# Attention, MLP and top-2 mixture in one kernel: w_in in eight loads, first low parts by GpSimd, one copy earlier

### What is the reference?

```python
# q, k, v: (4, 8, 576, 64); heads 0-3: window of 32, heads 4-7: window of 128, every 4th key
scores = where(masks, q @ k.T / 8, -1e9)
attn = exp(scores - max);  attn = attn / (sum(attn) + 1e-9)
x = (attn @ v) -> (2304, 512)
h = x @ w_in                        # (2304, 512) @ (512, 2048)
y = (h * cos(h)) @ w_out            # (2304, 2048) @ (2048, 512)
logits = y @ w_gate + noise * log1p(exp(y @ w_noise))      # 8 experts
out = sum over the top 2 experts of weight * relu(y @ w1[e]) @ w2[e]
```

### Which lines change?

It has three parts.

1. w_in comes in eight loads of 128 x 1024 (512 KB). Load j holds the chunks 2j and 2j+1 and is issued in SP's step 2j+4, behind the values; it waits until the two chunks of load j-3 are split. `w_raw` is twice as large and lies in the place of `x_hi` and `x_lo`. So `bf_raw` moves behind `identb` in the place of `g_hi`, and ScalarE waits for 15 splits before it writes the first high part of x, GpSimd for 16 before the first low part.
2. The low parts of the first tile's inputs are made by GpSimd (`low_x_first`) behind `normalise` in its steps 20 to 23, and no longer by VectorE.
3. VectorE's `copy_o(22)` moves from between `fine(0, 1)` and `gates(0, 1)` to the place ahead of `whole(0, 1)`.

```diff
-        w_raw = at(y_at, "w_raw", [P, TB, WCH])
+        W_AT = 4
+        w_raw = at(x2_at, "w_raw", [P, TB, 2, WCH])
+        assert TB * 2 * WCH <= 2 * DC * TT
...
-            def load_w(n):
-
-                if n >= TB:
-                    sp.wait_ge(wlo_done, n - TB + 1)
-                d, cols = w_chunk(n)
-                sp.dma_start(w_raw[:, n % TB, :], w_in_v[:, d, cols]).then_inc(w_loaded[n % TB], 16)
+            def load_w(j):
+
+                if j >= TB:
+                    sp.wait_ge(wlo_done, 2 * (j - TB) + 2)
+                d, cols = w_chunk(2 * j)
+                sp.dma_start(w_raw[:, j % TB], w_in_v[:, d, cols.start:cols.start + 2 * WCH]
+                             ).then_inc(w_loaded[j % TB], 16)
...
-                if 0 <= s - 5 < CHUNKS:
-                    load_w(s - 5)
+                if s % 2 == 0 and 0 <= s - W_AT < CHUNKS:
+                    load_w((s - W_AT) // 2)
...
             def round_w(n):
-                act.wait_ge(w_loaded[n % TB], 16 * (n // TB + 1))
+                j = n // 2
+                act.wait_ge(w_loaded[j % TB], 16 * (j // TB + 1))
...
                 if s == STEPS - DC:
                     act.wait_ge(o_evac, NT)
+                    act.wait_ge(wlo_done, CHUNKS - 1)
...
-                if s > STEPS - DC:
-                    split_x(0, (s - STEPS + DC - 1,))
             most(STEPS - 1)
...
-            split_x(0, (DC - 1,))
             over_sums(STEPS - 1)
...
             copy_prob(STEPS - 1)
+            copy_o(STEPS - 2)
             whole(0, 1)
             coarse(0, 1)
             fine(0, 1)
-            copy_o(STEPS - 2)
             gates(0, 1)
...
+            def low_x_first(d):
+                if d == 0:
+                    pool.wait_ge(wlo_done, CHUNKS)
+                pool.wait_ge(xhi_done, d + 1)
+                nc.gpsimd.tensor_tensor(x2[1][:, d, :], xT[:, d, 0:TT], x2[0][:, d, :], ALU.subtract
+                                        ).then_inc(xlo_done, 1)
...
                 if 0 <= s - 4 < CHUNKS:
                     split_w(s - 4)
+                if STEPS - DC <= s < STEPS:
+                    low_x_first(s - STEPS + DC)
```

More of the change, by code:

```diff
@@ L183, in program @@
         y_sb = sb("y_sb", [P, TB, DM])
-        y_at = nc.sbuf_base - 4 * TB * DM
         wo_raw = y_sb[:, 0:2, :]
@@ L270, in program @@
         assert PAIRS * (KW + S) + 3 * DM + 2 * H * TQ <= WE
-        bf_raw = at(x2_at, "bf_raw", [P, 2 * P + 3 * TK])
         mask = at(g2_at, "mask", [TQ, 3, 2 * TK], BF16)
         identb = at(g2_at + 12 * TK, "identb", [P, P], BF16)
+        bf_raw = at(g2_at + 12 * TK + 2 * P, "bf_raw", [P, 2 * P + 3 * TK])
+        assert 12 * TK + 2 * P + 4 * (2 * P + 3 * TK) <= 16 * TT
         WCH = F1 // 4
         CHUNKS = DC * F1 // WCH
-        w_raw = at(y_at, "w_raw", [P, TB, WCH])
+        W_AT = 4
+        w_raw = at(x2_at, "w_raw", [P, TB, 2, WCH])
+        assert TB * 2 * WCH <= 2 * DC * TT
         zero = table
@@ L769, in round_w @@
             def round_w(n):
-                act.wait_ge(w_loaded[n % TB], 16 * (n // TB + 1))
+                j = n // 2
+                act.wait_ge(w_loaded[j % TB], 16 * (j // TB + 1))
                 d, cols = w_chunk(n)
-                nc.scalar.activation(win[0][:, d, cols], w_raw[:, n % TB, :], ACT.Copy).then_inc(whi_done, 1)
+                nc.scalar.activation(win[0][:, d, cols], w_raw[:, j % TB, n % 2, :], ACT.Copy
+                                     ).then_inc(whi_done, 1)
             def round_wo(f):
@@ L1447, in split_w @@
                 d, cols = w_chunk(n)
-                nc.gpsimd.tensor_tensor(win[1][:, d, cols], w_raw[:, n % TB, :], win[0][:, d, cols],
+                nc.gpsimd.tensor_tensor(win[1][:, d, cols], w_raw[:, n // 2 % TB, n % 2, :], win[0][:, d, cols],
                                         ALU.subtract).then_inc(wlo_done, 1)
```

### What does the profiler show before the change?

One profiled execution on the slowest core, in us unless ns is written; L12 is line 12 of the kernel. 1 busy time (PEld: TensorE's weight loads), 2 busy tenths in 40 slices (PEclk: granted clock), 3 DMA queues, 4 the chain that ended last, 5 costly groups with the idle time before them and its releaser, 6 DMA issues. The chain is left out here.

```text
span 1072.5 us, 20660 instructions
## 1 busy us (share of the span) xinstructions
PE 1036.7 (97%) x5935; PEld 889.1 (83%) x5936; DVE 592.4 (55%) x1181; ACT 470.7 (44%) x1068; POOL 371.0 (35%) x403
## 2 busy tenths in 40 slices
PE   6988899999999999999999999999999999999997
PEld 5767799889989989899888878888888888888885
DVE  4877966677586586675886744333333323434222
ACT  4878545454544534543556323333243323333221
POOL 1766466222122222121231333333333433335322
PEclk9999999999999999999999999999999999999999
DMA  8877712000000000005006343434232343321211
GB/s 180 197 188 181 232 60 59 31 1 1 29 0 29 0 0 29 0 0 187 1 20 226 117 154 138 140 116 169 93 147 93 139 151 132 137 64 59 64 61 63
DMA packets 99288, 98.85 MB, mean 92 GB/s; under 512 B 70221, under 2 KB 70701, under 8 KB 99248
## 3 DMA queue, kind: packets, MB, share of 16 engines
q1 hardware_dynamic: 87872, 67.01, 21.0%
q0 software_dynamic: 9760, 30.94, 8.2%
q10 hardware_dynamic: 1616, 0.39, 0.2%
HBM read 79.44 MB, written 19.92 MB: 93 GB/s over the span
## 5 line engine op out<-in xcount | busy, mean ns | idle before, releaser
L1468 POOL TENSOR_TENSOR g_lo<-gate,g_hi 128x384 fp32r<-128x384 f32 x95 | 97.4, 1025 | 304.8 <-ACT g_hi L852 304.8
L146 PE MATMUL ps<-x_hi,w_lo 128*128 128x384 f32 x384 | 133.1, 346 | 1.0 <-DVE gate L1032 0.7
L894 ACT ACTIVATE h_hi<-ps 128x512 fp32r<-128x512 f32 x80 | 43.5, 595 | 202.2 <-PE ps L661 202.2
L146 PE MATMUL ps<-w_hi,h_lo 128*128 (+1 forms) x320 | 129.2, 404 | 2.9 <-DVE h_lo L1237 1.7
L146 PE MATMUL ps<-w_hi,xe_lo 128*128 (+1 forms) x320 | 129.4, 404 | 0.5 <-DVE w_lo L1217 0.5
L147 PE MATMUL ps<-x_lo,w_hi 128*128 128x384 f32 x384 | 129.6, 337 | 0.0
L148 PE MATMUL ps<-x_hi,w_hi 128*128 128x384 f32 x384 | 129.3, 337 | 0.0
L1248 DVE SCALAR_TENSOR_TENSOR res<-ps,table,acc 128x512 f32<-128x512 f32 x37 | 27.8, 750 | 177.9 <-DMA acc<-out,early_i 91.0
L147 PE MATMUL ps<-w_lo,h_hi 128*128 (+1 forms) x320 | 125.9, 394 | 0.0
L148 PE MATMUL ps<-w_hi,xe_hi 128*128 (+1 forms) x320 | 125.5, 392 | 0.0
L148 PE MATMUL ps<-w_hi,h_hi 128*128 (+1 forms) x320 | 125.0, 391 | 0.0
(11 more groups left out here) (197 smaller groups left out, 2093.0 us busy)
## 6 DMA issues: line engine op xcount, KB each, us to landing
xT<-in_w SPq DMA_DIRECT2D x32, 1024.0 KB, 5.3
out<-table SPq DMA_DIRECT2D x18, 256.0 KB, 3.3
y_rows<-y_sb SPq DMA_DIRECT2D x6, 768.0 KB, 3.5
w_raw<-in_w_in SPq DMA_DIRECT2D x16, 256.0 KB, 3.8
y_sb<-in_w_out SPq DMA_DIRECT2D x16, 256.0 KB, 2.6
q_raw<-in_q SPq DMA_DIRECT2D x40, 96.0 KB, 3.1
v_raw<-in_v SPq DMA_DIRECT2D x28, 128.0 KB, 2.9
k_raw<-in_k SPq DMA_DIRECT2D x37, 96.0 KB, 3.2
```

The source lines that it names most:

```text
L146: nc.tensor.matmul(psum, s_lo, m_hi, start=start, stop=False)
L894: nc.scalar.activation(h2[0][:, 4 * i:4 * i + 4, :], eT[:, 4 * i:4 * i + 4, :], ACT.Copy).then_inc(h_hi, 1)
L1468: nc.gpsimd.tensor_tensor(g2[1][:, f % 2, :], gate[:, f % 2, :], g2[0][:, f % 2, :], ALU.subtract).then_inc(glo_done, 1)
```

### What were the times without the change?

| what | us |
|---|---|
| median of 3 runs (1073.31 to 1075.35) | 1074.34 |
| the profiled execution | 1074.26 |
| its span, first to last instruction | 1072.5 |
| TensorE busy in the span | 1036.7 (97%) |
| VectorE busy | 592.4 (55%) |
| ScalarE busy | 470.7 (44%) |
| GpSimd busy | 371.0 (35%) |
| start of `first(0, 3)` | 132.79 |

### What did the forecast say?

TensorE is full in the MLP, so time can only come from attention and the handover: 4.5 (loads) + 1.9 (low parts) + 0.9 (handover) = 7.3 us, 1074.26 to 1067.0 us; range 1065.2 to 1071.2.

### Faster or slower?

Faster: a run takes 0.51% less time than it did.

The changed kernel takes 1070.03 us in the median of 7 runs (1065.31 to 1072.38), the kernel before 1074.34 (7 runs, 1073.31 to 1077.84): a ratio of 0.9949, 95% interval 0.9928 to 0.9971. By the medians the gain is 4.3 and 4.7 us, by the ratios 5.5 and 4.5, not the 7.3 forecast (the second interval allows 2.7 to 6.2 us, the first reaches 7.7); the time lies inside the range.

The account below looks back on a forecast made before the run.

Parts of the forecast that it names:

- floor of 4.23 us: Attention's loop: one step takes 4.23 us, read from copy_prob(3) to (8), which w_in doesn't touch.
- accounts of 5.34 and 1.86 us too many: Attention: copy_prob(8) to (18) 5.34 us over the loop's period, from late w_in and the cast; (18) to (20) 1.86, from VectorE's subtractions.
- SP's own issues: SP's queue in attention: about 0.5 us an issue; eight fewer by step 22 end its last k issue at 95.6 us.
- the slack: Rows of k in attention: 0.7 us to spare at SP's step 22, 1 to 3 in the steps before.
- rival A: SP's rows of q and k become the last to come; 3 us stay, 1070.0 us; chance 0.18.
- the clock at 118 us: TensorE at 1.2 GHz from 117.9 to 121.3 us; its idle time shrinks, the clock may stay up; hardly counts.
- rival E: GpSimd becomes the bound in attention's last steps: its subtraction delays normalise by 1.02 us in three steps; 1070.1 us; chance 0.04.
- the handover: copy_prob(20) to first(0, 3): 0.5 us reaching gates(0,1) plus 0.4 for TensorE, 0.9 us, bounds 0 and 1.9.
- The unreadable point: Handover: whether VectorE's sums wait for normalise(22), so normalise(23) ends at +9.3 or +9.7; it took +9.7.
- Rival C: VectorE gets ahead of the last normalise: whole(0,0) ends near +8.3, up to 1 us more gained, 1066.0; chance 0.10.
- B: Half the effect: 512 KB land in over 6 us, later loads late again, 2 us less, 1069.0; chance 0.06.
- D: Slower than before: each 512 KB load holds up the rows queued behind it; 1082 at 1 us further; chance 0.03.

Follow-up runs that it names:

- e0_after: The changed kernel measured and profiled a second time, against the kernel before: 1069.32 us (6 runs), ratio 0.9958.
- e1_loads_only: Kernel before with only w_in in eight loads; low parts by VectorE and copy_o(22) as before: 1072.33 us (12 runs), ratio 0.9981 to the kernel before.
- e3_copy_back: Changed kernel with copy_o(22) put back behind fine(0, 1): 1068.78 us (6 runs).
- e4_two_small: Changed kernel with each 512 KB load of w_in made as two of 256 KB at the same place: 1069.51 us (10 runs), ratio 0.9962 to the kernel before.
- e7_act_queue: Changed kernel with the eight w_in loads issued by ScalarE instead of SP: 1066.95 us (6 runs), ratio 0.9940 to the kernel before.
- e10_cast_act: Changed kernel with w_in loads on ScalarE's queue, values one SP step later, and the bfc cast by ScalarE: 1066.67 us, ratio 0.9923 to the kernel before.
- e11_twice: Changed kernel with each 512 KB load made a second time into a place nobody reads, 4 MB more: 1080.30 us (4 runs), ratio 1.0063 to the kernel before.
- e8_v_later: Changed kernel with the values loaded one SP step later: 1067.75 us (6 runs), ratio 0.9943 to the kernel before.
- e2_low_only: Kernel before with only the four low parts moved to GpSimd: 1071.84 us (12 runs), ratio 0.9976 to the kernel before.

### Why was the prediction right, and where its size was off?

**The direction and the range** held: the time lies between 1065.2 and 1071.2. Of the 7.3 us came 4.3 to 5.5.

**Period and excess.** The floor of 4.23 us and the accounts of 5.34 and 1.86 us too many held. Where nothing comes late the period is 4.19 to 4.26 in every kernel run, and the cast cost 0.67 (0.8 assumed).

**Part 1, mis-sized: 4.5 forecast, 3.51 and 2.01 in the two traces, 1.7 to 2.0 (at most 3.5) by itself.** The landing of 512 KB was estimated well, 4.8 against 5.0 us, and ScalarE's wait went, from 11.5 to 0.5 and, in `e0_after`, 1.3. The step that failed is "SP's own issues": it priced SP by 0.52 us for each issue and let eight issues fewer put k of step 22 at 95.6 us. SP's step 19 started at 82.83 us, as before; two small loads instead of one didn't move it, another queue for them didn't, 4 MB more did by 9.8 us, and 2.6 MB fewer by 1.1 to 4.0, depending on the execution that it is set against. The last load of w_in was issued at 82.35 us and not near 79.2; the last k issue of step 22 ended at 97.90 and not at 95.6. That SP is paced more by the bytes ahead of it than by the number of its issues fits all of this; how the bytes reach SP is not shown. Its longer issues, which the prediction had seen, stayed when ten chunks were left out. (The row at 98.82 was no sign of them: 0.96 us there is two issues of the usual 0.48.) So the slack was not 0.7 to 3 us but about none, and rival A, at 0.18 the likeliest of the others, came true in part: k late once by 1.2 us in one trace, five times by 3.4 us in all in another.

**A late row costs more than itself.** Neither the forecast nor rival A had this: with waits for k of 1.85 to 2.54 us the clock went to the 1.2 GHz level for 3.4 to 6.8 us, and the step lost 3.2 to 4.8 us, in `e1_loads_only`, `e3_copy_back`, `e4_two_small`, `e7_act_queue` and `e10_cast_act`. It may be why executions of the changed kernel spread from 1065.3 to 1072.4; that is not shown, for neither of its two profiled executions (1068.81 and 1068.32 us) has such a stretch.

**The clock in the first 27 us**, +1.25 us in the profiled execution, was in no term. The prediction looked at the clock at 118 us alone, and there it was right that the low stretch might go; what it was worth by itself no run shows.

**Part 2 held**: 1.74 of 1.9 us, GpSimd's subtraction 1.00 us as g_lo's 1.02, and rival E fell: GpSimd still idled 1.35 us or more ahead of `normalise(19)` to `(22)`. The rule of the Trainium skill that the prediction cites (GPSIMD Engine Reference, section Engine selection) is right about the engine (1.00 against 0.54 us) and wrong for this place, as forecast.

**Part 3 and the handover: 1.29 us against 0.9.** The chain was the one written down. The unreadable point, whether VectorE's small sum waits for GpSimd, is settled:

```profile
115.27 1.89 POOL L1443 TENSOR_TENSOR prob<-prob,rden 96x1024 f32<-96x1024 f32 x1 [1.35 <-DVE rden L1003]
117.50 1.89 POOL L1443 TENSOR_TENSOR prob<-prob,rden 96x1024 f32<-96x1024 f32 x1 [0.34 <-DVE rden L1003]
...
116.30 0.89 DVE L1001 TENSOR_SCALAR rsum<-rsum 96x8 f32<-96x8 f32 x1 [0.48 <-ACT prob L766]
117.55 2.07 DVE L1019 TENSOR_SCALAR x_row<-x_row 128x384 f32<-128x384 f32 x1
...
126.88 0.56 DVE L1038 TENSOR_TENSOR gate<-ps,angle 128x384 f32<-128x384 f32 x1 [0.68 <-ACT angle L847]
127.50 0.45 PE L146 MATMUL ps<-x_hi,w_lo 128*128 128x384 f32 x1 [1.15 <-DVE gate L1038]
```

The sum over 96x8 numbers took 0.89 us instead of 0.16 and ended with `normalise(22)` at 117.16; `normalise(23)` ended at 119.39, that is +9.66 (+9.7 forecast), and whole(0,0), now 2.07 us long, at +9.89 (+10.05). Both ended with GpSimd's instruction. This agrees with the lock that the Trainium skill, SBUF — State Buffer, section SBUF: two separate sides, describes: GpSimd shares a pair of ports with those VectorE instructions that run in a 2-port mode or have two inputs in SBUF; whichever starts first has the pair for its whole instruction, and the other is blocked. Rival C, VectorE ahead of the last `normalise`, did not happen. gates(0,1) started at +17.15 and not at +17.6: whole(0,0) ended 0.95 us earlier than before, and all of that reached gates(0,1), where the prediction let 0.5 of 0.8 through, since whole(0,1) now lasts 0.49 us and no longer 1.08. That is the other 0.4. And `first(0, 3)` waits 1.15 us for the gate, as said.

**Rivals B and D** fell as stated. But that more bytes make rows late is real: with those of w_in doubled (`e11_twice`) the kernel is 0.6% slower than before.

### What carries over to other kernels?

When loads are issued earlier, count the bytes that must be through by the time of each use, and not only the issues: here six issues fewer gave SP no lead in three traces of four. A wait removed from one load may come back at the next rows in line, as part of part 1 did here. Before reading an effect out of a queue's place in time, look at the same place in a second execution: here it moved by 3 us. And a TensorE wait near 2 us can cost twice itself, so two kernels of the same mean slack may differ in how often that happens.

### What did the runs show of the hardware?

- SP's step 19 started at 82.83, 83.38 and 82.89 us with w_in in eight loads, in sixteen and on ScalarE's queue; it started at 79.86 us in another execution with the eight loads (`e3_copy_back`) and at 92.6 us with 4 MB more. So neither the queue nor the number of loads made a difference beyond that spread.
- DMA share: about the same rate (193 and 194 GB/s from 20 to 90 us) came with a share of 0.82 in loads of 256 KB and of 0.94 in loads of 512 KB.
- ScalarE issued the eight loads in 0.34 to 0.37 us each, while SP's took 0.43 to 0.5 us and now and then up to 2.2 (`e7_act_queue`).
- A VectorE instruction over 96x8 numbers took 0.89 us instead of 0.16 while GpSimd ran one of 1.89 us, and one over 128x384 took 2.07 instead of 0.35.
- Clock: with waits for k of 1.85, 1.93, 2.0, 2.44 and 2.54 us, and of 2.95 and 4.42 us in `e11_twice`, TensorE was granted the 1.2 GHz level for 3.4 to 6.8 us, from within the wait in some and up to 1.7 us behind its end in others. Waits of 1.16, 1.42, 1.53 (`e8_v_later`) and 1.64 us (`e11_twice`) had none; one of 1.63 us for copy_q in `e2_low_only` was followed by 3.4 us at 1.2 GHz. So length alone doesn't separate them.
